# Attention steps of a fused attention and MoE kernel: exponents and scores issued in one routine per head group

### Which function is being tuned?

```python
# attention, per batch and head; q, k, v: (B, H, S, D) = (2, 8, 768, 40)
for t in range(S):
    m_new = np.maximum(f_gate[:, :, t] + m, i_gate[:, :, t])
    f_stab = np.exp(f_gate[:, :, t] + m - m_new)
    i_stab = np.exp(i_gate[:, :, t] - m_new)
    m = m_new
    C = f_stab * C + i_stab * outer(v_t, k_t)
    n = f_stab * n + i_stab * k_t
    y[:, :, t] = sigmoid(o_t) * (C @ q_t) / max(abs(n . q_t), 1)
x = y.transpose(0, 2, 1, 3).reshape(1536, 320)
x = ((x @ w_a) * (x @ w_b)) @ w_out                       # d_ff = 1536
out = sum over e of p[:, e] * (relu(x @ w1[e]) @ w2[e])   # 4 experts, d_ff = 1024
```

### What does the change do?

TensorE's two routines `exponents` (one head group) and `scores` (both groups) become one, `scores`, for one head group: the mask, the four exponents and the four score products of group g are issued together and signalled once, on `scores_ready`, which now counts two for each step. Group 0 of step n+1 stands after the carried outputs of step n and before its own outputs; group 1 stands after the memory update of step n and before the turning of the outputs. Both wait for `probs_ready` of the same group of the step before, in place of `decay_ready` and of both groups. ScalarE's decays wait for `scores_ready`; VectorE no longer waits for the scores, only for the decays. In the prologue group 0 stands before the six transposes of `g_i`, group 1 after them. No instruction that computes is added or removed.

```diff
--- before.py
+++ after.py
@@ -141,7 +141,7 @@
         mid_ready, late_step, late_cum = sem("mid_ready"), sem("late_step"), sem("late_cum")
         cum_ready, base_ready = sem("cum_ready"), sem("base_ready")
         ucol_ready, ub_ready = sem("ucol_ready"), sem("ub_ready")
-        exps_ready, scores_ready, decay_ready = sem("exps_ready"), sem("scores_ready"), sem("decay_ready")
+        scores_ready, decay_ready = sem("scores_ready"), sem("decay_ready")
         qdec_ready, eg_ready, qd_ready = sem("qdec_ready"), sem("eg_ready"), sem("qd_ready")
         vw_ready, probs_ready, ogate_ready = sem("vw_ready"), sem("probs_ready"), sem("ogate_ready")
         ot_ready, upd_ready, mem_ready = sem("ot_ready"), sem("upd_ready"), sem("mem_ready")
@@ -351,26 +351,20 @@
 
         @block.tensor
         def _(pe):
-            def exponents(n, c, b, g, first=False):
-
+            def scores(n, c, use, s, b, g, first=False):
+
+                if g == 0:
+                    pe.wait_ge(qk_in[s], 32 * (use + 1))
                 if not first:
-                    pe.wait_ge(decay_ready, 2 * n + (g - 1))
+                    pe.wait_ge(probs_ready, 2 * n + (g - 1))
                 nc.tensor.matmul(ps_e[g][:, :], ident_b[:, :], mask_b[:, :, :].rearrange("p a t -> p (a t)"), start=True, stop=False)
                 for j in range(4):
-                    last = nc.tensor.matmul(ps_e[g][:, j * P:(j + 1) * P], sel_h[0:80, b * H + 2 * j + g, :],
-                                            cum3[0:80, 0, bass.ds(c * P, P)], start=False, stop=(j == 3))
-                last.then_inc(exps_ready, 1)
-
-            def scores(n, use, s, first=False):
-
-                pe.wait_ge(qk_in[s], 32 * (use + 1))
-                if not first:
-                    pe.wait_ge(probs_ready, 2 * n)
+                    nc.tensor.matmul(ps_e[g][:, j * P:(j + 1) * P], sel_h[0:80, b * H + 2 * j + g, :],
+                                     cum3[0:80, 0, bass.ds(c * P, P)], start=False, stop=(j == 3))
+                rows = slice(ODD * g, ODD * g + D)
                 for j in range(PAIRS):
-                    for g in range(2):
-                        rows = slice(ODD * g, ODD * g + D)
-                        last = nc.tensor.matmul(ps_s[g][:, j * P:(j + 1) * P], qk_s[rows, s, 1, j, :], qk_s[rows, s, 0, j, :],
-                                                start=True, stop=True)
+                    last = nc.tensor.matmul(ps_s[g][:, j * P:(j + 1) * P], qk_s[rows, s, 1, j, :], qk_s[rows, s, 0, j, :],
+                                            start=True, stop=True)
                 last.then_inc(scores_ready, 1)
 
             def query_exponents(n, c, b, first=False):
@@ -422,24 +416,22 @@
                 for s in range(4):
                     n, b = 4 * cc + s, s % 2
                     nxt = more or s < 3
-                    c_next = 2 * cc + (s + 1) // 2
+                    ahead = (n + 1, 2 * cc + (s + 1) // 2, cc + (s + 1) // 4, (s + 1) % 4, 1 - b)
                     if s == 3 and nxt:
                         pe.wait_ge(late_cum, 2)
                     if nxt:
-                        exponents(n + 1, c_next, 1 - b, 0)
-                        query_exponents(n + 1, c_next, 1 - b)
+                        query_exponents(n + 1, ahead[1], 1 - b)
                     carried_outputs(n, b)
                     if nxt:
-                        exponents(n + 1, c_next, 1 - b, 1)
+                        scores(*ahead, 0)
                     else:
                         turn_x(2)
                         turn_x(3)
                     own_outputs(n, s, b)
-                    if nxt:
-                        scores(n + 1, cc + (s + 1) // 4, (s + 1) % 4)
                     if more or s < 2:
                         update(n, s, b)
                     if nxt:
+                        scores(*ahead, 1)
                         if not more and s == 2:
                             turn_x(0)
                             turn_x(1)
@@ -468,14 +460,13 @@
             warm_up(4)
             pe.wait_ge(const_ready, 3)
             pe.wait_ge(cum_ready, 1)
-            exponents(0, 0, 0, 0, first=True)
-            exponents(0, 0, 0, 1, first=True)
+            scores(0, 0, 0, 0, 0, 0, first=True)
 
             pe.wait_ge(u_ready, 1)
             for c in range(NC):
                 last = nc.tensor.transpose(ps_n[:, c * 2 * H:(c + 1) * 2 * H], g_i[:, c * P:(c + 1) * P], ident[0:2 * H, 0:2 * H])
             last.then_inc(u_turned, 1)
-            scores(0, 0, 0, first=True)
+            scores(0, 0, 0, 0, 0, 1, first=True)
             pe.wait_ge(cum_ready, 2)
             query_exponents(0, 0, 0, first=True)
             warm_up(1)
@@ -631,7 +622,7 @@
 
             def decays(n, b, g):
 
-                act.wait_ge(exps_ready, 2 * n + (g + 1))
+                act.wait_ge(scores_ready, 2 * n + (g + 1))
                 if g == 0:
                     act.wait_ge(ub_ready, n + 1)
                 for j in range(PAIRS):
@@ -783,7 +774,6 @@
             def probabilities(n, use, s, b, g, update=True):
                 heads = slice(g, H, 2)
                 dve.wait_ge(nat_in[s], 16 * (use + 1))
-                dve.wait_ge(scores_ready, n + 1)
                 dve.wait_ge(decay_ready, 2 * n + (g + 1))
                 nc.vector.tensor_tensor(pr[:, b, g].rearrange("p h t -> p (h t)"), dec[:, b, g].rearrange("p h t -> p (h t)"), ps_s[g][:, :],
                                         ALU.mult).then_inc(probs_ready, 1)
```

### What does the profiler show before the change?

How to read it: one execution, slowest core, us unless ns; L and a number is a source line. 1 busy time by engine, 2 the same in 40 slices (tenths; PEclk the granted TensorE clock), 3 DMA queues, 4 the chain that set the end, 5 groups by cost and what they waited for, 6 DMA issues and landing times.

```text
span 684.0 us, 9957 instructions
## 1 busy us (share of the span) xinstructions
PE 647.9 (95%) x3702; PEld 519.7 (76%) x3702; DVE 263.3 (38%) x446; ACT 173.9 (25%) x342; POOL 186.8 (27%) x151
## 2 busy tenths in 40 slices
PE   4887588999999999999999999999999999999998
PEld 1676476777777777777788888888888888888887
DVE  9899997422342223222332223223131322312222
ACT  5353333322332223222311212112121112111211
POOL 6855873003860000000860006700048100000000
PEclk9699989999999999999999999999999999999999
DMA  8256441000220000000230001300003000001011
GB/s 273 79 167 182 149 122 52 1 0 1 82 87 0 1 0 0 0 0 0 81 89 0 0 0 50 100 20 0 0 31 107 0 0 0 0 0 38 0 38 38
DMA packets 19283, 30.59 MB, mean 45 GB/s; under 512 B 3296, under 2 KB 12128, under 8 KB 19264
## 3 DMA queue, kind: packets, MB, share of 16 engines
q1 hardware_dynamic: 19264, 30.33, 14.5%
HBM read 28.36 MB, written 1.97 MB: 44 GB/s over the span
## 4 chain that ended last, share of the span: by engine, by line
PE 86%; DVE 10%; issue 3%; DVEq 1%; ACT 0%; ACTq 0%
PE bank L492 41%; PE bank L594 9%; PE bank L596 8%; PE bank L595 8%; PE bank L499 5%; PE bank L540 4%; PE bank L546 4%; PE bank L543 2%; DVE pr L788 1%; DVE mem L804 1%; DVE ub L768 1%; PE bank L372 1%; DVE vw L794 1%; PE bank L400 1%; PE bank L392 1%
## 5 line engine op out<-in xcount | busy, mean ns | idle before, releaser
L492 PE MATMUL bank<-xx,wab 128*128 (+1 forms) x840 | 219.4, 400 | 0.2 <-DVE xx L813 0.2
L492 PEld LDWEIGHTS bank<-xx,wab 128*128 128x128 f32 x840 | 152.5, 188 | 40.8 <-issue 10.2
L913 DVE SCALAR_TENSOR_TENSOR act_l<-bank,act_h 128x512 fp32r<-128x512 f32 x96 | 66.3, 691 | 248.9 <-ACT act_h L721 248.9
L721 ACT ACTIVATE act_h<-bank 128x512 fp32r<-128x512 f32 x96 | 57.4, 598 | 285.8 <-PE bank L499 164.6
L305 POOL TENSOR_TENSOR wab<-raw,zeros 128x768 fp32r<-128x768 f32 (+2 forms) x32 | 41.9, 1309 | 209.0 <-PE bank L546 125.3
L492 PE MATMUL bank<-xx,ex 128*128 x336 | 85.8, 394 | 0.0
L492 PEld LDWEIGHTS bank<-xx,ex 128*128 128x128 f32 x336 | 61.0, 188 | 12.1 <-issue 1.5
L874 DVE TENSOR_TENSOR prod<-prod,bank 128x512 f32<-128x512 f32 x36 | 24.8, 688 | 115.0 <-PE bank L492 115.0
L594 PE MATMUL bank<-ex,act_h 128*128 128x320 f32 x192 | 61.2, 319 | 1.2 <-DVE act_l L913 1.2
L594 PE MATMUL bank<-wab,act_h 128*128 128x320 f32 x192 | 61.3, 319 | 0.0
L595 PE MATMUL bank<-wab,act_h 128*128 128x320 f32 x192 | 59.3, 309 | 0.0
(11 more groups left out here) (122 smaller groups left out, 823.1 us busy)
## 6 DMA issues: line engine op xcount, KB each, us to landing
raw<-w SPq DMA_DIRECT2D x16, 320.0 KB, 2.9
raw<-w SPq DMA_DIRECT2D x16, 256.0 KB, 2.5
nat_s<-nat SPq DMA_DIRECT2D x12, 324.0 KB, 4.3
qk_s<-qk SPq DMA_DIRECT2D x24, 160.0 KB
raw<-w SPq DMA_DIRECT2D x16, 128.0 KB, 2.7
tok<-o_gate SPq DMA_DIRECT2D x3, 640.0 KB, 5.8
raw<-w_out SPq DMA_DIRECT2D x6, 320.0 KB, 3.1
raw<-w_a SPq DMA_DIRECT2D x4, 384.0 KB, 7.8
```

The lines of the kernel that those rows point to most:

```text
L492: last = nc.tensor.matmul(psum, a, b, start=start and i == 0, stop=stop and i == len(passes) - 1)
L721: nc.scalar.activation(act_h[:, f % 2, :], bank[f % 4][:, :], ACT.Relu).then_inc(hh_ready, 1)
L913: nc.vector.scalar_tensor_tensor(act_l[:, f % 2, :], bank[f % 4][:, :], 0.0, act_h[:, f % 2, :].bitcast(F32), ALU.max, ALU.subtract).then_ ...
```

### What were the times without the change?

| | before |
|---|---|
| time, median of 3 runs (lowest to highest) | 690.25 us (685.99 to 690.62) |
| time of the profiled execution | 685.99 us |
| its span | 684.0 us |
| PE busy over the span | 647.9 us (95%) |
| DVE busy | 263.3 us (38%) |
| ACT busy | 173.9 us (25%) |
| POOL busy | 186.8 us (27%) |

### What was predicted before the run?

VectorE was taken to set the pace in the attention, the first 114 of 684 us. Gains of 0.6 + 0.3 us, less a few tenths, made about 1 us of 690: likeliest 689.2 us, range 685 to 692.

### What happened to the run time?

The kernel now needs 0.51% more time.

| | before | after |
|---|---|---|
| median of 20 runs (lowest to highest) | 689.91 us (685.99 to 691.42) | 694.22 us (687.06 to 699.81) |
| profiled execution, time and span | 685.99 us, span 684.0 us | span 693.2 us |
| PE busy over the span | 647.9 us | 668.9 us |
| first matmul of the MLP starts at | 113.71 us | 122.94 us |
| from there to the end | 570.3 us | 570.3 us |

The kernel became slower: the ratio of after to before is 1.0051, with a 95% interval of 1.0028 to 1.0075. The profile of before is of its fastest run, that of after of an ordinary one.

A forecast was written before the change was run, and what follows sets the result against it.

The forecast's parts named there:

- The first step's wait shrinks: First attention step: VectorE's 1.9 us wait for scores shrinks as group 0's scores come earlier, giving about 0.6 us back.
- Some tenths more: Before each product of decays and scores: one semaphore wait fewer may give some tenths of a us, 0.3 in the sum.
- TensorE's work stays the same: Attention steps: TensorE, busy 68.15 of 86 us, keeps its work; each group's scores take half of 1.16 us.
- the step it looked at: One profiled attention step: group 1's exponents ready near 58.3 us, decays done near 59.5, VectorE taking them at 61.00.
- VectorE sets the pace, and the slack holds: Attention steps: VectorE, busy 79.43 of 86 us, sets the pace; group 1's decays keep some 1.5 us of slack.
- counter-case: Half-clock steps: group 1's later decays hold VectorE about 0.9 us in each of eight, giving 697 us; over 1% slower: 0.05.
- Decays wait for scores: First attention step: group 0's decays, 1.18 us on ScalarE, end VectorE's wait once its scores come earlier.
- group 1 later: Attention steps: group 1's decays done near 59.5 us against 58.3, within slack; attention's end moves some tenths either way.

### Why was the prediction wrong?

It gave 689.2 us with a range of 685 to 692, about 1 us less than before; the kernel took 694.22 us against 689.91 and was 0.5% slower. The time stayed within 1%, as it had thought most likely, but the side and the range were wrong.

**The main cause** is that the change puts the exponents of head group 0 for the next step behind the carried outputs, in place of ahead of them. With that one move made in the kernel before, the time rose by 0.39% (0.12 to 0.65%; 691.53 us against 689.23); with that one move taken back in the changed kernel, 0.10% was left (-0.20 to 0.39%; 689.98 us) of its 0.51% (0.28 to 0.75%). A third pair says the same: with the scores of both groups issued in turn again, 692.33 us with the exponents behind and 689.51 with them ahead. The second pair alone would be thin, since its intervals overlap a little; the three together carry it.

The carried outputs wait for the decayed queries that VectorE makes, and exponents ahead of them fill that wait. In the kernel before, the move raised TensorE's wait for these queries from 1.2 to 4.5 us. In the changed kernel, where TensorE has more to do, it is only 2.2 against 1.4 us, so there the filled wait is the smaller part: the exponents, and with them the decays that VectorE needs, come later. VectorE waited 9.3 us for decays in the changed kernel and 4.0 with the move taken back; with the scores in turn, 6.5 and 4.1. Each of these is one profile.

**"The first step's wait shrinks": this step failed.** VectorE waited 1.9 us for the scores in the first step, and the prediction took 0.6 us of it back, since group 0's scores stand earlier. It put no price on group 0's exponents, which now stand between the carried outputs and these scores, and the 0.6 comes out only if the carried outputs run as they had before. In the profile after, TensorE stood idle for 0.36 us ahead of them, did them at half clock in 2.08 us in place of 1.22, and had the exponents (two pieces of 0.43 us) and the scores (2.0 us) still to do. VectorE waited 3.7 us for the decays of the first product and 3.0 for the next. In the timeline of after (start us, us, engine, line; in brackets the idle time before and what ended it):

```profile
27.17 2.08 PE L386 MATMUL bank<-qd,mem 128*128 128x128 f32 x8 [0.36 <-DVE qd L789]
...
33.32 0.69 DVE L778 TENSOR_TENSOR pr<-dec,bank 128x512 f32<-128x512 f32 x1 [3.74 <-ACT dec L630]
...
38.70 0.69 DVE L778 TENSOR_TENSOR pr<-dec,bank 128x512 f32<-128x512 f32 x1 [3.01 <-ACT dec L630]
```

The move looked early, since the group's scores came ahead of the step's own outputs; but its exponents, and the decays with them, came later. Some tenths more were to come from one semaphore wait fewer before each product; no run shows them.

**"TensorE's work stays the same": wrong in size, and not what cost the time.** The count of matmuls stayed, but the scores took 33.6 us in place of 14.9: at full clock each group took 1.16 us by itself, where both together had taken 1.16, and more of them ran at half clock. The prediction gave each group half of 1.16 us. With 1.16 for each, its own sum for the step it looked at leaves, by estimate, 0.3 us between group 1's decays and their use, not 1.5. Yet with the exponents ahead and the scores still at 31.6 us the kernel took 689.98 us against 689.23, and with 23.1 us of scores in the kernel before 689.07 against 689.34: what they cost by themselves is below what these intervals resolve, about 0.3%.

**"VectorE sets the pace, and the slack holds": right for most steps at full clock.** It failed where TensorE was at half clock: of VectorE's 9.3 us of waits for decays, 8.6 lie before 50 us, and TensorE had half clock until 46.7. There the prediction's own counter-case had most of the mechanism: decays that come late by TensorE's clock and hold VectorE, though it named those of group 1 alone, and the longest wait was for group 0. It gave that 697 us and little weight, and didn't ask whether the change makes the stretches at half clock longer. It does. An estimate of them is (1 - granted clock) x 2 x span, averaged over the runs that the ratios count: 40 us for after (18 runs) and 35 us for before (28 runs); with the exponents ahead again it was 32 us (11 runs). Among the runs of after the time goes with the clock: 687.06 us at a mean granted clock of 0.980, 696.99 at 0.966. Over its 18 runs that is some 0.4 us of time for each us more at half clock.

**"Decays wait for scores" and "group 1 later"** were taken as harmless, and the runs agree: with both still in place and only the exponents put back ahead, 0.10% remained, with an interval that holds zero.

**What stays open.** How much of the loss is the longer path on TensorE at a given clock, and how much the additional time at half clock. The move acts on both. In the kernels with group 0's exponents ahead of the carried outputs the profiles show full clock from 27.5 to 29.7 us on; with them behind, and no dummy matmuls added, from 30.7, 36.1 and, in the change, 46.7. But the clock doesn't seem to be all: with the exponents moved alone in the kernel before, the runs had about 38 us at half clock against 35, which at 0.4 us each is an estimate of 1.2 us, while the median rose by 2.3. And with a second round of dummy matmuls, which gave full clock at 27.4 us, the changed kernel still took 694.33 us (5 runs) and fell to half clock later. So the two weren't separated.

### What carries over to other kernels?

Work that an engine does while it waits for another costs little where it stands, and can cost its full length anywhere else: before moving an instruction, look at what the engine waits for right behind it. Read from which partitions neighbouring small matmuls draw: here an interchange of two loops raised their time at full clock from 1.16 to 1.71 us a step, and issuing the two groups apart doubled it, without any change in their count. And where one engine has slack at full clock, work out the slack at half clock too, and ask whether the change alters how long that clock lasts.

### What did the runs show of the hardware?

The fp32 matmuls over 40 partitions overlapped when they alternated between partitions 0 to 39 and 64 to 103: 16 passes took 1.16 us at full clock. The same 16 took 1.71 us with the 8 of one group ahead of the 8 of the other, and with the groups in separate places 8 passes took 1.16 us by themselves.

TensorE can stay at half clock while its rows show it busy without a break. After the change it was busy for 19.00 of 19.00 us between 27.4 and 46.4 us and had a granted clock of 0.50 throughout, while in the kernel before it was busy for 3.32 of 3.40 us, from 24.0 to 27.4 us, and rose at 27.7. The Trainium skill, "TensorE: Matmul & The Clock Gate", section "What's actually happening", has the gate follow how busy TensorE has been of late. The fall after an idle stretch agrees (in before it was idle from 11.3 us and at half clock from 14); these 19 us don't, and no run here tells what was missing.
